# Attention with key norms by TensorE for six chunks, and the first two pairs' substitutions in turn on VectorE

## The edit

Six changes in the attention:
1. For chunks 0 to 5, ScalarE squares the channel-major keys (in `kq`), and TensorE sums them over channels by products with a column of ones (`norm`). ScalarE takes the root straight from PSUM. From chunk 6 on, norms are made as before.
2. The loads change order: the channel-major tiles of four chunks come first, with no wait between them, and the token-major keys later.
3. `W` and `tmp` are doubled, and the substitutions of pairs 0 and 1 run on VectorE one operation of each in turn, once pair 0's is about half done. The evictions of chunks 2 and 3 stand within pair 0's substitution.
4. `finish` writes T before P, and P has a semaphore of its own.
5. Chunk 0's value, state, query and `z_part` products are issued before the loop.
6. The eviction of chunk 5's second half stands behind `finish(1)`.

The diff, cut to its core:

```diff
-        W = sb("W", [128, BLK, BLK])
-        tmp = sb("tmp", [128, 256])
+        W = [sb(f"W{i}", [128, BLK, BLK]) for i in range(2)]
+        tmp = [sb(f"tmp{i}", [128, 256]) for i in range(2)]
+        dense = sb("dense", [128, DM])
...
# loads (SyncE)
-            for c in range(2):
-                load_kt(c)
             sp.dma_start(beta[:], beta_d).then_inc(s_beta, 16)
-            for c in range(2):
+            for c in range(4):
                 for part in range(2):
                     load_kq(c, part)
             for c in range(2):
-                load_kt(c + 2)
-            for c in range(2):
                 load_vt(c)
-            sp.wait_ge(s_q, 1)
-            for part in range(2):
-                load_kq(2, part)
-            sp.dma_start(wr[:], wroute_d).then_inc(s_wr, 16)
-            sp.wait_ge(s_q, 4)
-            for part in range(2):
-                load_kq(3, part)
-            for c in range(4, 6):
                 load_kt(c)
-            sp.wait_ge(s_win, 1)
             for c in range(4, KRING):
                 for part in range(2):
                     load_kq(c, part)
+            sp.dma_start(wr[:], wroute_d).then_inc(s_wr, 16)
+            for c in range(2, KTRING):
+                load_kt(c)
             load_vt(2)
-            for c in range(6, KTRING):
-                load_kt(c)
...
# ScalarE
+            def key_squares(c):
+                act.wait_ge(s_kq[c], 32)
+                if c >= 2:
+                    act.wait_ge(s_nf, c - 1)
+                nc.scalar.activation(by_channel(c), kq[:, c, :, 0:C], ACT.Square).then_inc(s_nk, 1)
...
-            squares(0)
+            for c in range(2):
+                key_squares(c)
             root(0)
-            squares(1)
+            for c in range(2, 4):
+                key_squares(c)
             diagonal(0)
+            root(1)
             diagonal(1)
-            root(1)
-            squares(2)
-            squares(3)
-            first_block(0)
-            z_out(0)
+            for c in range(4, KRING):
+                key_squares(c)
+            root(2)
             diagonal(2)
             diagonal(3)
-            root(2)
+            squares(3)
+            residual(0)
+            z_out(0)
+            first_block(0)
...
# VectorE: finish
-                v.transpose(P[:, s:s + 2, :, BLK:C].rearrange("p s u i -> p i (s u)"), W[:])
+                v.transpose(T[:].rearrange("p u k -> p k u"), X[:].rearrange("p i k -> p k i")).then_inc(s_inv, 1)
                 if signal:
                     dve.sem_inc(s_quiet, 1)
-                v.transpose(T[:].rearrange("p u k -> p k u"), W[:].rearrange("p i k -> p k i")).then_inc(s_inv, 1)
+                v.transpose(P[:, s:s + 2, :, BLK:C].rearrange("p s u i -> p i (s u)"), X[:]).then_inc(s_pt, 1)
 
-            def advance(work, us):
+            def advance(work, us, beside=iter(())):
                 while us > 0:
                     took = next(work, None)
                     if took is None:
                         return
                     us -= took
+                    next(beside, None)
...
-            sums(0)
             scales(0)
             for c in range(2):
                 for a in range(2):
                     gram_out(c, a)
-            sums(1)
+            scales(1)
             work = steps(0)
+            advance(work, 7.0, scale_ops(2))
+            for a in range(2):
+                gram_out(2, a, True)
+            advance(work, 4.0)
+            for a in range(2):
+                gram_out(3, a, True)
+            advance(work, 3.0)
+            first, work = work, steps(1, True)
             advance(work, 1.0)
-            scales(1)
-            advance(work, 1000.0)
+            advance(first, 1000.0, work)
             finish(0, True)
-            for c in range(2, 4):
-                for a in range(2):
-                    gram_out(c, a)
-            sums(2)
-            work = steps(1)
-            advance(work, 1.0)
-            scales(2)
-            advance(work, 1.0)
             gram_out(4, 0)
...
# TensorE
+            def norm(c):
+                pe.wait_ge(s_nk, c + 1)
+                for u in order:
+                    for e in range(2):
+                        o = DM + c * 8 + place(u).start // D
+                        ins = nc.tensor.matmul(pS[tokens(u, e), parity(u), o:o + 1], by_channel(c)[half(e), u],
+                                               dense[half(e), 0:1], start=True, stop=True)
+                ins.then_inc(s_nf, 1)
...
-            for g in range(6):
+            gram(0)
+            norm(0)
+            norm(1)
+            gram(1)
+            norm(2)
+            gram(2)
+            norm(3)
+            for g in range(3, 6):
                 gram(g)
-            z_part(0)
+            norm(4)
+            norm(5)
             for g in range(6, 9):
                 gram(g)
+            value_part(0)
+            state_part(0)
+            query_part(0)
+            z_part(0)
```

More of the change, by code:

```diff
@@ L59, in attention @@
         T = sb("T", [128, 2 * NP, BLK])
-        W = sb("W", [128, BLK, BLK])
-        tmp = sb("tmp", [128, 256])
+        W = [sb(f"W{i}", [128, BLK, BLK]) for i in range(2)]
+        tmp = [sb(f"tmp{i}", [128, 256]) for i in range(2)]
         MB = sb("MB", [128, 2, NP, C])
-        sq = sb("ksq", [128, 4, NP, D])
+        sq = sb("ksq", [128, 2, NP * C])
         Zs = sb("Zs", [128, NP, BLK])
@@ L94, in attention @@
         s_zero = sem("s_zero")
+        s_dense = sem("s_dense")
         s_zp = sem("s_zp")
         s_sq = sem("s_sq")
+        s_nk = sem("s_nk")
+        s_nf = sem("s_nf")
+        s_pt = sem("s_pt")
         s_red = sem("s_red")
@@ L166, in scores, with by_channel, by_token @@
             return pB[:, 1, 0:E + 1] if h == 2 * NC - 1 else pX[:, DM:DM + E + 1]
+        def by_channel(c):
+            return sq[:, c % 2].rearrange("p (u n) -> p u n", n=C)
+        def by_token(c):
+            return sq[:, c % 2, 0:NP * D].rearrange("p (u d) -> p u d", d=D)
         @block.sync
@@ L235, in _ @@
         def _(pool):
+            nc.gpsimd.memset(dense[:], 1.0).then_inc(s_dense, 1)
             nc.gpsimd.memset(mup[:], 1.0)
@@ L285, in _ @@
                     mask(c, a)
-            for c in range(2):
-                values(c)
-                keys(c)
-            for c in range(2, 4):
+            for a in range(2):
+                mask(2, a)
+            for a in range(2):
                 window()
-                for a in range(2):
-                    mask(c, a)
+                mask(3, a)
+            window()
+            values(0)
+            window()
+            keys(0)
+            window()
+            values(1)
+            window()
+            keys(1)
+            window()
             for a in range(2):
@@ L327, in squares @@
                     act.wait_ge(s_kt[c % KTRING], 16 * (c // KTRING + 1))
-                    if j >= 2:
-                        act.wait_ge(s_red, c - 3)
-                    nc.scalar.activation(sq[:, c % 4], ktok[:, c % KTRING], ACT.Square).then_inc(s_sq, 1)
+                    if c >= 8:
+                        act.wait_ge(s_red, c - 7)
+                    nc.scalar.activation(by_token(c), ktok[:, c % KTRING], ACT.Square).then_inc(s_sq, 1)
             def root(j):
                 cols = slice(2 * j * NP, 2 * j * NP + 2 * NP)
-                act.wait_ge(s_red, 2 * j + 2)
-                nc.scalar.activation(nrm[:, cols], n2[:, cols], ACT.Sqrt).then_inc(s_nrm, 1)
+                if j < 3:
+                    act.wait_ge(s_nf, 2 * j + 2)
+                    for c in (2 * j, 2 * j + 1):
+                        ins = nc.scalar.activation(
+                            nrm[:, c * NP:c * NP + NP].rearrange("p (a two i) -> p two a i", two=2, i=4),
+                            pS[:, :, DM + c * 8:DM + c * 8 + 8].rearrange("p two (a i) -> p two a i", i=4), ACT.Sqrt)
+                    ins.then_inc(s_nrm, 1)
+                else:
+                    act.wait_ge(s_red, 2 * j - 4)
+                    nc.scalar.activation(nrm[:, cols], n2[:, cols], ACT.Sqrt).then_inc(s_nrm, 1)
             def diagonal(c):
@@ L344, in first_block @@
             def first_block(c):
-                act.wait_ge(s_inv, c // 2 + 1)
+                act.wait_ge(s_pt, c // 2 + 1)
                 for t in range(2):
@@ L362, in x_out, with residual @@
                 ins.then_inc(s_p, 1)
+            def residual(c):
+                act.wait_ge(s_rf, c + 1)
+                for p in range(2):
+                    nc.scalar.copy(R[:, :, p], pieces(pY[:, p, 0:DM])).then_inc(s_r, 1)
             def turn(h):
@@ L373, in _ @@
             nc.scalar.activation(warm[:], mup[:, 0:1], ACT.Sqrt)
-            squares(0)
+            for c in range(2):
+                key_squares(c)
             root(0)
-            squares(1)
+            for c in range(2, 4):
+                key_squares(c)
             diagonal(0)
+            root(1)
             diagonal(1)
```

(139 more changed lines are left out.)

## The computation

```
def _attn_ref(q, k, v, beta):
    k_n = k / (np.linalg.norm(k, axis=-1, keepdims=True) + 1e-06)
    state = np.zeros((B, H, D, D))
    for t in range(S):
        kt, vt, bt = (k_n[:, :, t], v[:, :, t], beta[:, :, t, None])
        y[:, :, t] = np.einsum('bhd,bhde->bhe', q[:, :, t], state)
        v_old = np.einsum('bhde,bhd->bhe', state, kt)
        state = state + bt[:, :, :, None] * np.einsum('bhd,bhe->bhde', kt, vt - v_old)
    return y
```

## The kernel as it stood

| | before |
|---|---|
| time, median of 3 runs | 973.02 us (969.2 to 978.98) |
| profiled execution: time, span | 973.0 us, 971.1 us |
| busy: PE, DVE, ACT, POOL | 86%, 49%, 36%, 13% of the span |
| mean granted TensorE clock | 0.911 |
| last product of the attention's chunks on PE | 286.6 us into the span |

### One profiled run, no edit

The page is one execution under the profiler, slowest core; times in us unless marked ns, Lnnn a source line. Parts: engine busy times, 40 slices in busy tenths (PEclk is TensorE's granted clock), DMA queues, the critical chain, the costliest instruction groups (busy, mean ns, idle before and its releaser), DMA issues. The chain is left out here.

```text
span 971.1 us, 22712 instructions
## 1 busy us (share of the span) xinstructions
PE 836.7 (86%) x9706; PEld 749.8 (77%) x9706; DVE 472.5 (49%) x876; ACT 353.9 (36%) x620; POOL 127.8 (13%) x148
## 2 busy tenths in 40 slices
PE   4077899899992499999739999999999999999996
PEld 3066778788872499999728898888888888888885
DVE  5978979997008256666525543223223223233222
ACT  3134455554531245555344532422322232132111
POOL 5111231322000223424300000000000000000000
PEclk9579779997865699999959999999999999999999
DMA  8304222211103596666520002002002001001001
GB/s 292 151 28 141 83 86 84 70 54 35 36 18 131 205 363 233 212 221 225 179 98 1 1 1 65 1 1 66 1 1 65 0 0 32 0 0 32 1 1 33
DMA packets 23152, 78.78 MB, mean 81 GB/s; under 512 B 3456, under 2 KB 12800, under 8 KB 20384
## 3 DMA queue, kind: packets, MB, share of 16 engines
q1 hardware_dynamic: 20064, 63.04, 19.6%
q0 software_dynamic: 2432, 7.47, 2.3%
q10 hardware_dynamic: 576, 7.08, 1.8%
HBM read 64.99 MB, written 12.58 MB: 80 GB/s over the span
## 5 line engine op out<-in xcount | busy, mean ns | idle before, releaser
L1387 PE MATMUL pg<-xT,wg 128*128 128x512 f32 x648 | 164.7, 397 | 1.7 <-DVE xT L1319 1.7
L1371 PE MATMUL po<-wo,hh 128*128 128x384 f32 x864 | 163.7, 337 | 0.1
L1329 DVE TENSOR_TENSOR hf<-pv,sil 128x512 f32<-128x512 f32 x72 | 49.8, 691 | 226.8 <-PE pv L1387 200.9
L1387 PE MATMUL pv<-xT,wv 128*128 128x512 f32 x648 | 158.7, 389 | 0.0
L1371 PEld LDWEIGHTS po<-wo,hh 128*128 128x128 f32 x864 | 153.2, 188 | 5.6 <-DVE hh L1331 0.4
L1387 PEld LDWEIGHTS pv<-xT,wv 128*128 128x128 f32 x648 | 121.7, 188 | 26.1
L1387 PEld LDWEIGHTS pg<-xT,wg 128*128 128x128 f32 x648 | 121.1, 190 | 26.3 <-DVE xT L1319 3.0
L1280 ACT CAST hh<-hf 128x512 fp32r<-128x512 f32 x72 | 44.7, 621 | 151.4 <-DVE hf L1329 151.4
L1276 ACT ACTIVATE sil<-pg 128x512 f32<-128x512 f32 x72 | 43.2, 600 | 151.1 <-PE pg L1387 151.1
L1331 DVE TENSOR_TENSOR hh<-hf,hh 128x512 fp32r<-128x512 f32 x72 | 49.8, 692 | 49.4 <-ACT hh L1280 49.4
L1123 PE MATMUL ph<-xh,w1h 128*128 128x256 f32 x576 | 71.8, 285 | 2.1 <-DVE xh L1075 2.1
(11 more groups left out here) (191 smaller groups left out, 1026.8 us busy)
## 6 DMA issues: line engine op xcount, KB each, us to landing
w1s<-in_w SPq DMA_DIRECT2D x9, 1536.0 KB, 6.9
w2s<-in_w SPq DMA_DIRECT2D x9, 1536.0 KB, 6.4
kq<-in_kq SPq DMA_DIRECT2D x12, 512.0 KB, 6.5
ktok<-in_ktok SPq DMA_DIRECT2D x12, 384.0 KB, 5.3
vt<-in_vtok SPq DMA_DIRECT2D x12, 384.0 KB, 3.2
kq<-in_kq SPq DMA_DIRECT2D x24, 192.0 KB, 3.3
x<-xs SPq DMA_DIRECT2D x24, 192.0 KB, 2.1
xt<-x SPq DMA_DIRECT2D x6, 768.0 KB, 4.8
```

The source lines that it names most:

```text
L1329: v.tensor_tensor(hf[:], pv[f % 2][:], sil[:], ALU.mult).then_inc(s_hf, 1)
L1371: ins = nc.tensor.matmul(po[j][:, 0:DM], a[:, j * 128:(j + 1) * 128], w[:, f, :], start=(f == 0 and n == 0), stop=(f == K2 - 1 and n == 2))
L1387: ins = nc.tensor.matmul(ps[:], a[:, k, c], x[:, k, :], start=(k == 0 and n == 0), stop=(k == KD - 1 and n == 2))
```

## Timing with the edit

The kernel now needs 0.67% more time.

The changed kernel takes 979.1 us (median of 20 runs, 970.42 to 987.83) against 972.83 us (968.33 to 982.68, 20 runs): ratio 1.0067, 95% interval 1.0042 to 1.0092. It is slower, by about 6.5 us. The prediction was 966.5 us.

The account below looks back on a forecast made before the run. VectorE was taken to set the pace in the attention's first hundred microseconds. Chunk 2 near 93 instead of 98.98 us, with the loop unchanged, keeps about 6 us of 973, plus a little from T ahead of P: 966.5 us, between 957 and 975.

Parts of the forecast that it names:

- The late start: Attention's front: VectorE's first eviction at about 15.5 us instead of 12.75, pair 0's substitution at about 24.7 instead of 20.22.
- The stall behind the transpose: VectorE behind pair 0's transpose: some 3 us waiting for norms of chunks 4 and 5, tiles landing at about 26.5 us.
- Operations in turn: VectorE, substitutions of pairs 0 and 1: about 52 alternating operations each hide about 0.1 us, 5 us saved.
- Chunk 0's P products start about 8.3 us on, at 70 us, as before: TensorE: P products 8.3 us after pair 0's T begins near 61.7 us; chunk 0's value, state and query products already done.
- Chunk 2 starts when TensorE is ready, near 93 us: TensorE: pair 1's T ends near 90 us, so chunk 2 no longer waits; starts near 93 instead of 98.98 us.
- The loop behind takes the same time: Attention loop after chunk 2's start: length unchanged, so about 6 us of 973 are kept.
- the strongest way to slower: Later transfers, stall behind first transpose 12 us or more: chunk 2 later than before, about 978 us; slower given 0.07.
- the 6 us it counted on the other side: Gain from chunk 2 starting near 93 instead of 98.98 us, about 6 us of 973 kept.

Follow-up runs that it names:

- the norms alone: Kernel before plus only the TensorE norms of chunks 0 to 5 and the new order of loads: 985.32 us, ratio 1.0107 to the kernel before.
- the order alone: Changed kernel with token norms and loads of before; its order on VectorE, TensorE and GpSimd stays: 968.14 us, ratio 0.9898 to the kernel before.

## Afterwards

### Why the prediction was wrong

**The main cause.** The kernel became slower because the new norms hold VectorE up at the start. VectorE waits 5.0 us for a Gram product that stands behind norm products, so that pair 0's substitution begins at 27.7 us instead of 20.2. It waits another 3.1 us behind its first transpose for the norms of chunks 4 and 5, and chunk 2, from which the loop runs on, starts at 103.5 us instead of 99.0. With the norms and loads alone put into the kernel before, it took 1.0107 times as long (1.0069 to 1.0145). With the rest of the change alone it took 0.9898 (0.9843 to 0.9953). The whole change measured 1.0067 (1.0042 to 1.0092). With only VectorE's two waits for norms taken out of it, by moving four steps, it measured 0.9971 (0.9936 to 1.0006).

**The late start: seen, but too small.** The prediction counted a first eviction at 15.5 us; it came at 15.49. But it put the substitution at 24.7 us, and it began at 27.7. The missing 3 us lie in VectorE's wait of 5.00 us for the last Gram product of chunk 1, which the prediction put at nothing. That product stood behind chunk 3's norm products on TensorE, and TensorE stopped in the middle of those for 2.46 us with nothing that the profile shows to wait for.

**The stall behind the transpose: right by luck.** About 3 us were counted, and it was 3.12. The prediction had it wait for the tiles of chunks 4 and 5, which it put at 26.5 us. (By its own 285 GB/s and 2.5 us, those tiles, behind 1.57 MB of values and keys, come to 30.1 us, and chunks 0 and 1 to 9.9 us, not 9.5.) But with VectorE's two waits taken out, ScalarE squared these tiles from 24.3 us on. In the changed kernel it squared them at 27.72, behind a copy that waits for the late eviction. So the norms and the transpose were late together, and the difference stayed.

**Operations in turn: right.** About 52 operations and 5 us were expected. The 48 operations done in turn took 10.85 us (53.26 us to the end of the last, 64.11). One after the other, the same two halves took 8.4 us each in the kernel before, pair 0's from 37.03 to 45.40 us and the like of pair 1's from 23.39 to 31.74. That saves 5.9 us.

**"Chunk 0's P products start about 8.3 us on, at 70 us, as before": wrong by 5 us.** T began at 64.3 instead of 61.7 us, and the P products came 10.7 us after it, at 75.0. TensorE had waited 11.4 us for T, and its granted clock from 64 to 76 us was 0.50, the 1.2 GHz level. The two groups of 64 products ahead of the P products took 1.92 us each; at full clock such a group takes 1.20.

**"Chunk 2 starts when TensorE is ready, near 93 us": this is the step that failed.** It did start when TensorE was ready, with no wait for T. But TensorE was ready at 103.5 us. The prediction's 93 us is 70 us and the length of chunks 0 and 1 in the kernel before, from the P products to the next pair: 28.6 us less the 5.84 us of waiting, so 22.8. It measured 28.5 us, because the same products took 5.9 us more of TensorE's time at a lower clock, which the prediction put at nothing. TensorE over that length before, in the changed kernel, and in the changed kernel without VectorE's two waits (columns: stretch, length, PE busy, PEclk, DMA share, GB/s):

```profile
70.34:98.98 28.64, 19.44 (x725) 0.92 0.44 128
75.01:103.53 28.52, 25.36 (x721) 0.71 0.28 86
70.16:98.64 28.48, 25.48 (x720) 0.71 0.30 87
```

The idle time beside the wait for T stayed the same: 3.36 us before, 3.16 after. Chunk 1's P products now waited 1.89 us for chunk 5's second eviction, which the change had moved behind pair 1's transposes, but two stops of TensorE that the kernel before had there (1.34 and 1.17 us) were gone. With the norms alone the same products took 19.5 us at a clock of 0.92, with the order alone 26.5 us at 0.68. The third row tests the step on its own. There the P products start at 70.2 us, as predicted, and chunk 2 still at 98.6 instead of 93. So of the 10.5 us by which chunk 2 missed, 4.9 are VectorE's late start and 5.6 the longer products.

In the kernel before, the value, state and query products of chunk 0 follow T; the changed kernel does them ahead of it, in a stretch where nothing waits for them, and leaves TensorE idle for 11.4 us afterwards. That this idle time lowered the clock fits the order of events, but no run held the clock up to test it.

**Was the clock the loss, then?** By the rows above it ate the gain, but it doesn't make the loss alone. The norms alone, with a clock of 0.84 and 0.94 in the two stretches from 64 to 99 us, lost 1%; the order alone, with 0.50 and 0.73, won 1%. Without the 5.9 us, chunk 2 would have started near 97.6 us, 1.4 us before its old time; this is an estimate from the rows above. Filling TensorE's wait with nine unread products brought the first group back to 1.20 us, but the clock from 76 to 99 us stayed at 0.72, chunk 2 started at 104.1 us and the kernel took 1.0117 (1.0072 to 1.0162).

The clock over the whole execution is a rival of another kind, since it moves the time of one kernel by more than the change does. An estimate at equal mean clock (a line for each kernel with one common slope, through all 92 executions that list their clock) puts the changed kernel 3.6 us above the kernel before, the norms alone 10.1 above, the order alone 3.5 below, and the changed kernel without the two waits 0.3 below, each to within 2 us. The four stand in the same order as by the ratios.

**"The loop behind takes the same time": about right, and the strongest way to slower was the true one.** The prediction named a later chunk 2 as that way, at 978 us, but asked for a stall of 12 us or more; 8.1 us in two places (5.00 and 3.12) were enough, because the 6 us it counted on the other side did not come. Chunk 2 started 4.5 us late and the kernel lost about 6.5 us. With the norms alone it started 7.4 us late and the loss was about 10 us. Why the order alone gained about 1%, or the 3.5 us above, although chunk 2 started there at 99.15 us, the time of before, is not settled. Its VectorE was 5.8 us ahead at pair 2, which can save waits in the loop, but no run isolates that, and its one profile shows no gain before the last chunk. Without the two waits VectorE was 4.9 us ahead as well (94.21 us), and only 0.3% were gained, with an interval that reaches 1.0006.

### What to carry to other kernels

An engine's new source of data is priced by the last wait it brings, not by the work it takes away: six norms made on TensorE took 5.4 us of sums off VectorE, and put 8.1 us of waits in front of its longest chain. Put what feeds a long chain behind the chain's start where it isn't needed yet; moving four steps undid the loss here. When a serial chain is moved against another engine, take its length at the clock and with the neighbours it will have, not from the trace where its products were packed together: here the same 720 products took 25.4 us instead of 19.4.

### What the runs showed of the hardware that was not expected

TensorE stopped in the middle of batches of small products, with no semaphore to wait for that the profile shows. In the changed kernel's front it stood for 0.36 us up to 15.72 us, for 2.46 us up to 22.90 and for 0.25 us up to 29.71, with about 128 products, each with its weight load, from one stop to the next. The longest of the three fell where the transfers kept the DMA engines busy at 0.9 or more; but a stop of 0.96 us, ahead of 272.01 us, fell where they moved nothing (share 0.00). The Trainium skill, in "Runtime: NRT & Kernel Launch", section "Instruction fetch mechanics", says that an engine's instruction memory is refilled by DMA in blocks of 256 instructions, and that crossing a block's boundary is mostly hidden. The spacing agrees with that; the 2.46 us was not hidden. That the fetch is the cause was not tested.

Independent VectorE operations in turn hide part of each other: a pair of them starts every 0.43 to 0.47 us, where the two alone took 0.6 us and more. A VectorE operation of the substitution's first step, 30 elements a partition, took 1.07 us in three runs in which GpSimd began its masks at the same time (at 60.6 us in the kernel before, at 23.9 with the order alone, at 26.4 without the two waits), and 0.20 or 0.21 us where GpSimd was idle. The granted clock in the attention's last chunks, from 240 to 290 us, was 0.71 in the profiled execution before and 0.98 in the one after. It hid an 8 us delay in the profile pair of this change; the loss showed only in the 20 runs of each kernel.
